# Splitting P ahead of queries and keys, with weights loaded step by step and a shorter mask, in an attention and two-MLP kernel

**Profile.** How to read it: one execution, slowest core, us unless ns; L and a number is a source line. 1 busy time by engine, 2 the same in 40 slices (tenths; PEclk the granted TensorE clock), 3 DMA queues, 4 the chain that set the end, 5 groups by cost and what they waited for, 6 DMA issues and landing times.

```text
span 692.8 us, 9312 instructions
## 1 busy us (share of the span) xinstructions
PE 627.4 (91%) x2904; PEld 505.1 (73%) x2904; DVE 466.9 (67%) x983; ACT 364.0 (53%) x765; POOL 474.5 (68%) x604
## 2 busy tenths in 40 slices
PE   2887888888898888888999999999999999999996
PEld 1555677676676676666788888888888888888885
DVE  5672766666667666666422225988888888888884
ACT  3763444444454444444322226766677666776664
POOL 4677767777766766667776776767767767767652
PEclk9999999999999999999999999999999999999998
DMA  7986121212121212110132221000001000010001
GB/s 218 262 258 175 45 62 31 62 51 76 46 72 46 77 47 77 46 45 1 44 112 93 91 92 61 2 0 1 1 3 59 1 0 1 0 62 1 0 1 61
DMA packets 67798, 41.30 MB, mean 60 GB/s; under 512 B 13984, under 2 KB 62112, under 8 KB 67744
## 3 DMA queue, kind: packets, MB, share of 16 engines
q1 hardware_dynamic: 67744, 40.66, 20.3%
HBM read 37.49 MB, written 3.15 MB: 59 GB/s over the span
## 4 chain that ended last, share of the span: by engine, by line
PE 64%; DVE 19%; ACT 9%; issue 5%; POOL 2%; DMA 0%; DVEq 0%; ACTq 0%; SPq 0%; POOLq 0%
PE ps L599 30%; PE ps L630 26%; DVE k_lo L961 4%; ACT arena L730 4%; ACT kq_hi L749 3%; DVE kq_hi L964 3%; DVE pt_lo L977 3%; DVE ps L1008 3%; DVE arena L955 2%; PE ps L556 2%; POOL arena L418 1%; DVE stats L986 1%; PE ps L543 1%; PE ps L557 1%; PE ps L558 1%
## 5 line engine op out<-in xcount | busy, mean ns | idle before, releaser
L599 PE MATMUL ps<-xT_hi,wi_hi 128*128 128x512 f32 x384 | 153.6, 400 | 3.3 <-POOL wi_lo L399 2.6
L599 PE MATMUL ps<-xT_hi,wi_lo 128*128 128x512 f32 x384 | 150.7, 392 | 0.0
L599 PE MATMUL ps<-xT_lo,wi_hi 128*128 128x512 f32 x384 | 150.2, 391 | 0.0
L409 POOL TENSOR_TENSOR wo_lo<-w_raw,wo_hi 128x512 fp32r<-128x512 f32 x96 | 125.5, 1308 | 8.0
L399 POOL TENSOR_TENSOR wi_lo<-w_raw,wi_hi 128x512 fp32r<-128x512 f32 x96 | 124.1, 1293 | 7.9
L407 POOL TENSOR_SCALAR wo_hi<-w_raw 128x512 fp32r<-128x512 f32 x96 | 72.1, 751 | 46.2 <-PE ps L630 46.2
L418 POOL TENSOR_SCALAR arena<-arena,stats 128x256 f32<-128x256 f32 (+1 forms) x96 | 44.2, 466 | 82.1 <-DVE stats L988 81.8
L394 POOL TENSOR_SCALAR wi_hi<-w_raw 128x512 fp32r<-128x512 f32 x96 | 59.6, 620 | 52.8 <-PE ps L599 52.8
L1014 DVE TENSOR_TENSOR g_lo<-ps,g_hi 128x512 fp32r<-128x512 f32 x96 | 65.9, 687 | 33.0 <-ACT g_hi L813 32.6
L599 PEld LDWEIGHTS ps<-xT_hi,wi_hi 128*128 128x128 f32 x384 | 72.7, 189 | 17.3 <-POOL wi_lo L399 3.0
L813 ACT ACTIVATE g_hi<-ps 128x512 fp32r<-128x512 f32 x96 | 57.9, 603 | 52.0 <-DVE ps L1008 44.1
(11 more groups left out here) (85 smaller groups left out, 1200.5 us busy)
## 6 DMA issues: line engine op xcount, KB each, us to landing
w_raw<-in_moe_w_in_dram SPq DMA_DIRECT2D x32, 256.0 KB, 2.9
w_raw<-in_moe_w_out_dram SPq DMA_DIRECT2D x32, 256.0 KB, 3.1
arena<-in_k_dram SPq DMA_DIRECT2D x52, 112.0 KB, 2.5
arena<-in_q_dram SPq DMA_DIRECT2D x60, 64.0 KB, 2.3
arena<-in_v_dram SPq DMA_DIRECT2D x12, 256.0 KB, 3.6
out_dram<-arena SPq DMA_DIRECT2D x12, 256.0 KB, 2.3
arena<-in_v_dram SPq DMA_DIRECT2D x10, 192.0 KB, 2.9
arena<-in_k_dram SPq DMA_DIRECT2D x4, 448.0 KB, 5.2
```

Source lines behind the costliest of these rows:

```text
L409: pool.tensor_tensor(wo_lo[:, n % 2], src, wo_hi[:, n % 2].bitcast(F32), ALU.subtract).then_inc(wo_lo_done, 1)
L599: mm = pe.matmul(dst, ws[:, n % 2, w], xs[:, kd, tok], start=i == 0, stop=i == 3 * KD - 1)
```

**Starting point.**

- measured, 3 runs: median 691.63 us (688.99 to 693.01)
- profiled execution: its time, its span: 694.64 us, 692.8 us
- TensorE busy, of the span: 627.4 us (91%)
- VectorE, ScalarE, GpSimd busy: 466.9, 364.0, 474.5 us
- attention alone, slice 10 to 30 us: TensorE busy 14.71 of 20 us, DMA share 0.82
- attention alone, slice 30 to 60 us: TensorE busy 25.13 of 30 us, DMA share 0.98
- shared steps, slice 180 to 260 us: TensorE busy 68.81 of 80 us, VectorE 52.87, GpSimd 55.28
- MLPs alone, slice 390 to 692 us: TensorE busy 297.54 of 302 us
- one shared step: pt_hi of P on ScalarE: 0.59 us
- the same step: k_lo of the keys on VectorE: 1.10 us

**Task.**

```python
# attention: B=2, H=8, S=768, D=64; n_global=8, n_local=96
rel = pos[:, None] - pos[None, :]
is_global = pos[None, :] < n_global
is_local = (rel >= 0) & (rel < n_local)
keep = is_global | is_local
dist = np.where(is_global & ~is_local, n_local, np.abs(rel))
scores = scale * (q @ k.T) - slopes * dist          # slopes: one per head
scores = np.where(keep, scores, -1e9)
a = np.exp(scores - scores.max(-1)); a = a / (a.sum(-1) + 1e-9)
x = (a @ v) laid out as (1536, 512)
# MLP 1: w_in (512, 2048), w_out (2048, 512)
h = x @ w_in;  x = np.maximum(0.01 * h, h) @ w_out
# MLP 2, same shapes
h = x @ w_in
P = a0 + a1*h + a2*h**2 + a3*h**3
Q = 1 + |b0|*|h| + |b1|*h**2
out = (P / (Q + 1e-6)) @ w_out
```

**Change tried.**

- Order: in a shared step ScalarE and VectorE split P of the pair before first, and then queries and keys of the new pair.
- Scores: in the shared steps both heads' scores lie side by side in PSUM bank 6 (before: banks 6 and 7). TensorE waits once, for the pair before's scores to be read, and VectorE reads when both heads are there.
- Weights: w_in and w_out have semaphores of their own. Five blocks are loaded in the early stage (before: eleven, and the other five at its end), the others one a shared step. GpSimd splits blocks 0 and 1 of w_in at the start.
- Tables: the distances of all 384 columns (own tile, and window) come from ten operations on GpSimd and four on VectorE, in place of eight on each tile's columns. ScalarE makes the tables of two heads in each of the first four early steps.
- Flag: three operations on VectorE in place of six on GpSimd. The scores of the pairs 0 and 1 are computed ahead of the branch.

```diff
-    def s_bank(j):
-        return 2 * (j % 2) if j < AHEAD else 6
+    def s_slot(j, h):
+        return (2 * (j % 2) + h, 0) if j < AHEAD else (6, h * W)
...
             load_queries_and_keys(0)
             load_values(0)
+            load_weights_in(0, 0)
             load_queries_and_keys(1)
             load_values(1)
...
-            for f in range(3):
-                load_weights(0, f)
+            load_weights_in(0, 1)
...
                 load_queries_and_keys(2)
-                for f in range(3, 5):
-                    load_weights(0, f)
+                load_weights_out(0, 0)
+                load_weights_out(0, 1)
                 load_values(2)
...
                 load_twice(AHEAD)
+                load_weights(0, 4)
                 sp.wait_ge(table_done, H)
-                for f in range(11, NF):
-                    load_weights(0, f)
                 load_values(TIL + 1)
                 for j in range(AHEAD + 1, PAIRS):
                     load_twice(j)
+                    f = j - AHEAD - 1 + EARLY_WEIGHTS
+                    if f < NF:
+                        load_weights(0, f)
...
# GpSimd
+            def causal(c0, c1, base):
+                pool.affine_select(out=rel[:, c0:c1], in_=rel[:, c0:c1], compare_op=ALU.is_ge, fill=float(FAR), base=base,
+                                   pattern=[[-1, c1 - c0]], channel_multiplier=1).then_inc(iota_done, 1)
...
-                if n + 1 < 2 * STEPS and not (attend and n == 0):
+                if 0 < n < 2 * STEPS - 1:
                     split_w_in(n + 1)
...
                 for hp in range(KD):
                     make_first_tables(hp)
+                    if hp == 0:
+                        high_w_in(0)
+                low_w_in(0)
                 for s in range(AHEAD + 4):
                     if s < AHEAD:
                         scale_p(s)
+                    if s == 1:
+                        high_w_in(1)
+                    if s == 2:
+                        low_w_in(1)
                     if s >= 4:
                         split_early_x(s - 4)
-                    if s == 9:
-                        high_w_in(0)
-                    if s == 11:
-                        low_w_in(0)
-                split_w_in(1)
...
# TensorE, scores(j)
+                if j == AHEAD:
+                    pe.wait_ge(x_copied, 2 * (AHEAD - 1))
+                else:
+                    pe.wait_ge(max_done, 2 * j)
                 for h in range(2):
-                    if j == AHEAD and h == 0:
-                        pe.wait_ge(early_x_done, AHEAD)
-                    elif j > AHEAD and h == 0:
-                        pe.wait_ge(max_done, 2 * j)
-                    elif j > AHEAD:
-                        pe.wait_ge(x_lo_done, 2 * (j - AHEAD))
-                    dst = ps[:, s_bank(j) + h, c * P:W]
+                    dst = ps[:, s_slot(j, h)[0], s_slot(j, h)[1] + c * P:s_slot(j, h)[1] + W]
...
# ScalarE, step(n)
+                if attend and AHEAD < j <= PAIRS:
+                    split_p(j - 1)
                 if attend and AHEAD <= j < PAIRS:
                     high_kq(j)
-                if attend and AHEAD < j <= PAIRS:
-                    split_p(j - 1)
...
# VectorE
-                    dve.wait_ge(s_ready, 2 * j + h + 1)
+                    dve.wait_ge(s_ready, 2 * j + h + 1 if j < AHEAD else 2 * j + 2)
...
+                if attend and AHEAD < j <= PAIRS:
+                    low_p(j - 1)
                 if attend and AHEAD <= j < PAIRS:
                     low_kq(j)
-                if attend and AHEAD < j <= PAIRS:
-                    low_p(j - 1)
...
+            dve.tensor_scalar(beyond, rel, count[:, 1:2], BIG, ALU.is_ge, ALU.mult).then_inc(setup, 1)
+            dve.tensor_scalar(others, key, count[:, 0:1], BIG, ALU.is_ge, ALU.mult).then_inc(setup, 1)
...
+            link(dve.tensor_tensor(beyond, rel, beyond, ALU.max))
+            link(dve.scalar_tensor_tensor(within, others, count[:, 1:2], beyond, ALU.max, ALU.min))
```

More of the change, by code:

```diff
@@ L40, in attention_mlp_mlp @@
     COUNTS_DONE = 4
-    FIRST_TILE_DONE = COUNTS_DONE + 8
-    OTHER_TILES_DONE = FIRST_TILE_DONE + 8
+    DISTANCES_DONE = COUNTS_DONE + 4
+    EARLY_WEIGHTS = 5
     assert H * D == DM and NGLOB + REACH == P and FIRST == NF
@@ L130, in attention_mlp_mlp @@
         kq_in = cut(3072 + 3 * KD * P, 2, 3 * W)
-        tmp = [w_raw[:, NF - 1 - i // 2, i % 2 * 512:(i % 2 + 1) * 512].rearrange("p (k w) -> p k w", k=2)
-               for i in range(6)]
+        tmp = [w_raw[:, NF - 1 - i // 2, i % 2 * 512:i % 2 * 512 + 3 * P] for i in range(6)]
         den = cut(1536, 3, 512)
@@ L156, in attention_mlp_mlp @@
         w_in_s = [sem(f"w_in{i}") for i in range(NF)]
+        w_out_s = [sem(f"w_out{i}") for i in range(NF)]
         ident_done = sem("ident_done")
@@ L275, in load_values, with load_weights_in @@
                                  v[b_].rearrange("g s c -> s g c")[k0:k0 + n]).then_inc(v_in_s[i % 2], 16)
-            def load_weights(mlp, f):
-                w_in, w_out = ((w_in1, w_out1), (w_in2, w_out2))[mlp]
+            def load_weights_in(mlp, f):
+                w_in = (w_in1, w_in2)[mlp]
                 if mlp:
@@ L282, in load_weights, with load_weights_out @@
                              w_in[:, f * P:(f + 1) * P].rearrange("(k p) c -> p k c", p=P)).then_inc(w_in_s[f], 16)
-                sp.dma_start(w_raw[:, f, 512:1024], w_out[f * P:(f + 1) * P, :]).then_inc(w_in_s[f], 16)
+            def load_weights_out(mlp, f):
+                w_out = (w_out1, w_out2)[mlp]
+                sp.dma_start(w_raw[:, f, 512:1024], w_out[f * P:(f + 1) * P, :]).then_inc(w_out_s[f], 16)
+            def load_weights(mlp, f):
+                load_weights_in(mlp, f)
+                load_weights_out(mlp, f)
             sp.dma_start(counts[:, 0:2], n_global.bitcast(I32).partition_broadcast(P)).then_inc(small_in, 16)
@@ L299, in _ @@
                 load_queries_and_keys(2)
-                for f in range(3, 5):
-                    load_weights(0, f)
+                load_weights_out(0, 0)
+                load_weights_out(0, 1)
                 load_values(2)
                 load_queries_and_keys(3)
-                for f in range(5, 8):
-                    load_weights(0, f)
+                load_weights(0, 2)
                 load_values(3)
                 load_queries_and_keys(4)
-                for f in range(8, 11):
-                    load_weights(0, f)
+                load_weights(0, 3)
                 load_values(4)
                 load_twice(AHEAD)
+                load_weights(0, 4)
                 sp.wait_ge(table_done, H)
-                for f in range(11, NF):
-                    load_weights(0, f)
                 load_values(TIL + 1)
@@ L321, in _ @@
                 sp.wait_ge(iota_done, 8)
-                sp.wait_ge(setup, FIRST_TILE_DONE)
-                for f in range(3, NF):
+                sp.wait_ge(setup, DISTANCES_DONE)
+                load_weights_out(0, 0)
+                load_weights_out(0, 1)
+                for f in range(2, NF):
                     load_weights(0, f)
@@ L358, in _, with line @@
             key = tmp[1].bitcast(I32)
-            def line(dst, c0, c1, kind, base, step, per_row):
-                pool.iota(dst[:, kind, c0:c1], [[step, c1 - c0]], base=base,
+            def line(dst, c0, c1, base, step, per_row):
+                pool.iota(dst[:, c0:c1], [[step, c1 - c0]], base=base,
                           channel_multiplier=per_row).then_inc(iota_done, 1)
[L365 to L372, removed]
+            def causal(c0, c1, base):
+                pool.affine_select(out=rel[:, c0:c1], in_=rel[:, c0:c1], compare_op=ALU.is_ge, fill=float(FAR), base=base,
+                                   pattern=[[-1, c1 - c0]], channel_multiplier=1).then_inc(iota_done, 1)
+            line(rel, 0, P, 0, -1, 1)
+            line(rel, P, P + NGLOB, FAR, 0, 0)
+            line(rel, P + NGLOB, 3 * P, REACH, -1, 1)
+            line(key, 0, P, 0, 1, 0)
+            line(key, P, P + NGLOB, 0, 1, 0)
+            line(key, P + NGLOB, 3 * P, FAR, 0, 0)
+            pool.wait_ge(iota_done, 6)
+            causal(0, P, 0)
+            causal(P + NGLOB, 3 * P, REACH)
             def split_v(j):
@@ L390, in high_w_in @@
                 f = n % NF
-                pool.wait_ge(w_in_s[f], 32 * (n // STEPS + 1))
+                pool.wait_ge(w_in_s[f], 16 * (n // STEPS + 1))
                 if n >= 2:
@@ L403, in split_w_out @@
                 f = n % NF
+                pool.wait_ge(w_out_s[f], 16 * (n // STEPS + 1))
                 if n >= 2:
@@ L431, in make_first_tables @@
                 for h in (2 * hp, 2 * hp + 1):
-                    pool.tensor_scalar(tables[0][:, h], tmp[5][:, 0, P:W], -SLOPES[h] / SCALE, 1.0,
+                    pool.tensor_scalar(tables[0][:, h], tmp[2][:, 0:P], -SLOPES[h] / SCALE, 1.0,
                                        ALU.mult, ALU.mult).then_inc(first_table_done, 1)
```

(41 more changed lines are left out.)

**After the run.** The edit saved 4.2% of the run time.

The changed kernel takes 662.28 us (median of 4 runs, 661.83 to 664.34), the kernel before, on the same chip, 692.17 us. The ratio is 0.9582, with a 95% interval of 0.9545 to 0.9619: about 30 us less.

The account below looks back on a forecast made before the run. The change was taken to act only on the first 320 us, chiefly TensorE's wait for pt_lo in the shared stage; MLPs alone keep TensorE busy, unchanged. Savings 24 + 3 + 1.5 + 2 = 30.5 us gave 661 us, range 650 to 673.

Parts of the forecast that it names:

- The forecast of 24 us for the shared steps: Shared steps: of TensorE's 1.37 us wait a step for pt_lo, 0.9 us stays as gain; over 27 steps about 24 us.
- the split of queries and keys would lose all its slack: Shared steps: the query and key split ends near 207.9 us, just when the scores, moved up by 1.4 us, want it.
- VectorE's wait for both heads' scores: Shared steps: VectorE now waits for the scores of both heads, about 0.3 us later.
- The hand-over to the first product steps: First weight splits move into GpSimd's idle start; TensorE's 2.6 us wait for wi_lo goes, about 2 us net.
- The early stage: First stage: second tile's mask operations mostly leave the chain, about 3 us; flag and first tile's shorter mask, another 1.5 us.
- Spreading the weight loads: First stage: changes little, since the chain there holds no transfer but the counts.
- The way to a slower kernel: Shared steps: query and key split makes scores late by, say, 1.7 us a step; about 700 us, slower given 0.02.
- the other terms: Outside the shared steps: masks 3 us, flag and first tile's shorter mask 1.5 us, first weight splits 2 us.

**Why the prediction was right, and what it mis-sized.**

**The main cause.** The kernel went from 692.17 to 662.28 us, and most of that is the order in which ScalarE and VectorE serve TensorE in the shared steps. With the order alone changed in the kernel before, the time was 672.28 us (ratio 0.9708). With all of the change but the order, it was 693.45 us (ratio 1.0015), as long as before. Before, TensorE waited 35.7 us in 26 steps for the low part of P, which stood on VectorE behind 1.8 us of subtractions for the next pair's queries and keys, which TensorE needed only later. Operands needed first now come first: that wait is gone, and the 29 steps take 231.8 us in place of 255.5.

**The forecast of 24 us for the shared steps** held: 23.7 us. It said that 1.37 us of wait a step would go and about 0.9 stay as gain (0.82 in fact), because the split of queries and keys would lose all its slack. That happened: TensorE's remaining wait is for that split, 12.7 us in 27 steps. About 1 us of the 23.7 is clock and not order: with the first weight splits alone put back to their old places, which leaves these steps as they are, the clock was low at their start (0.50 from 70 to 72 us), as it was before (0.50 from 72 to 74), and they took 232.7 us in place of 231.8.

**What eats the rest was priced wrongly.** The prediction took the durations of the two subtractions of the split from the trace of before (1.10 us for the keys, 0.72 for the queries), saw the split end just in time, and put the loss on VectorE's wait for both heads' scores, 0.3 us. Measured, the two take 0.99 and 1.40 us, 2.39 in place of 1.82. The queries' part now runs while GpSimd subtracts for wo_lo, the low part of w_out; before, it ran beside a shorter operation. In the changed kernel the chain that ended last goes, in the steps from 194 to 222 us, from the transposes over ScalarE and these two subtractions to the scores, and not over VectorE's reading of the scores. With GpSimd's subtraction cut to 8 columns in the blocks of those steps, the queries' part took 0.42 us, TensorE had nothing to wait for from 205 to 214 us, its idle time in the 29 steps fell from 13.0 to 3.0 us, and the kernel took 647.42 us, although VectorE's wait for the scores was still there (15.9 us in 27 steps; 8.9 in 28 in the changed kernel). So a subtraction held up by GpSimd's, and not the later reading of the scores, is what the shared steps still lose. The prediction left 0.47 us a step as loss (1.37 less 0.9), and the wait is 0.47 us (12.7 in 27): that this agrees is luck, as the cause was another. The run that cut the subtraction also took work from GpSimd, so its 15 us are the price of the subtraction and the collision together.

**One bank for both heads' scores** did little in the new order: 233.1 us for the 29 steps with two banks and the old loads, and with one bank and the new loads 232.7 when the clock was low at their start, as in that run, and 231.8 when it was not. In the old order it went with a loss: 262.2 us against 255.5. There VectorE's reading of the scores lies on the chain, and it starts after four products in place of two, 0.24 us later in each step; 29 times that is 7.0 us. So the 0.3 us that the prediction charged to the new order is a cost of the old one. The prediction did not see that this price depends on the order.

**The hand-over to the first product steps** was forecast at 2 us and gave 4.1 (first product of the MLP to first scores of the shared steps, 15.8 us before and 11.7 after). TensorE's wait of 2.6 us for wi_lo, the low part of w_in, went, as said. But behind that wait TensorE had also run slowly: before, the granted clock was 0.73 from 60 to 62 us and 0.50 from 62 to 64, that is the lower of its two levels, 1.2 GHz in place of 2.4, and twelve products took 4.44 us, against 2.77 at full clock. With the first splits alone put back to their old places, the wait, the slow products and 4.2 us came back (668.12 us, ratio 0.965), and the seven traces agree: 15.8 to 16.0 us in the three with the late splits, 11.7 in the four with the early ones. The term was right in its mechanism and missed the clock.

**The early stage** was forecast at 3 + 1.5 us for the masks and the flag and gave 3.3: the first product moved from 54.8 to 51.5 us. A part of the differences between single traces is the load of n_global and n_local, which VectorE waits for at the start: until 4.1 us before, and until 4.2 to 5.8 us in the others. Counted from there, the first product comes after 50.7 us in the two kernels with the old masks and after 47.2 to 47.8 in the five with the new ones, so the gain is 2.9 to 3.5 us. It isn't owed to the weight loads or the first weight splits: with the first put back it is 47.7 us, with the second 47.2. The changes to the masks, the flag and the first scores were not run one by one, so which of them brings it is not shown.

**Spreading the weight loads** was said to change little, and it does: with nearly the old loads and a DMA share of 1.10 in the slice 30 to 60 us, the ratio was 0.958, equal to that of the changed kernel. The busier DMA queues cost nothing here, as nothing on TensorE's path waited for them.

**The way to a slower kernel** was a query and key split late by more than the 1.37 us saved. TensorE waits 0.39 us for it in the step shown, and 0.47 on the mean (12.7 us in 27 steps). Its price of 700 us was 27 times 0.33 us (1.7 less 1.37) above the time before, and left out the 6.5 us that the other terms were to bring; with them that path gives about 694 us.

**What to carry to other kernels.**

Where several engines prepare operands for one that works in program order, sort each engine's queue by when the operand is wanted: the wait to look for is one for an operand whose maker stood behind work that is wanted later (here 35.7 us, and 22.4 us of gain from exchanging two calls on each of two engines). Before such an exchange, price the moved operations beside what the other engines will be doing at their new time, not by their durations at the old one. And judge a part of a change together with the rest: the parts other than the order were worth nothing in sum in the old order (5.4 us won ahead of the shared steps, 6.7 lost in them) and 1.3% on top of the new one.

**What was not expected of the hardware.**

- VectorE's subtraction of 64x256 elements takes 0.42 us beside a GpSimd operation that starts with it, and 1.40 us when GpSimd's subtraction of 128x512 has already begun. In the step shown, wo_lo ran from 204.69 to 206.29 us and VectorE's operation ended at 206.57, 0.28 us later. That distance returns: in 28 steps of the kernel before it began beside wo_hi and took 0.72 us, in 27 of the changed kernel beside wo_lo and took 1.40 us, and each time it ended 0.26 to 0.29 us after GpSimd's operation. wo_lo itself takes 1.60 us in place of 1.32 in those 27 steps: it starts while VectorE still works on the keys, for another 0.45 us. The Trainium skill, "SBUF — State Buffer", section "Who interferes with whom", says that a VectorE instruction with two SBUF inputs contends with a GpSimd instruction that reads SBUF, and its section "SBUF: two separate sides" calls the shared pair of ports an exclusive lock that goes to whichever starts first. The trace agrees: both operations read two SBUF tensors, and the one that started later got longer by 0.98 us (1.40 against 0.42).
- The low clock after a stretch with little TensorE work doesn't always come. Before, TensorE worked 0.68 us from 58 to 60 and 0.72 us from 60 to 62, and the clock was at 0.50 from 62 to 64 us. After, it worked 1.21 us from 60 to 62 and 0.82 from 62 to 64, and the clock stayed at 1.00. With the old order put back into the changed kernel, it worked 1.24 us from 62 to 64 and 0.80 from 64 to 66, much as after, and the clock fell to 0.50 from 66 to 68 us. The executions of one kernel differ in it too: thirteen of the kernel before had mean clocks of 0.990 to 1.000, and the times at the two ends were 695.90 and 690.41 us. A difference of a microsecond or two between two single traces can be this.
